# Fused attention, soft MoE and gated MLP: token logits as pairs of tiles, the turning of the combine weights elsewhere, the weight loads cut differently

## The diff under test

`logits`, `take_logits` and `sum_logits` work on 128 columns in place of 256. The groups 0 and 1 of 32 rows take the first tile of a pair, and 2 and 3 the second. Each adds two pieces of phi in two rounds (y), so there are eight products 128 wide in place of four 256 wide. One closing product with `pair_sum` (64 columns, new in the constants, which grow from 196 to 260 columns) takes the place of two.

`turn_c(0)` moves from behind the second product of expert 3 to behind that of expert 1. `turn_c(1)` stands behind that of expert 7, and `turn_c(2)` behind the transposes of the experts' sum, where `warm` products stood. Three banks take the place of bank 6, and the waits between the turns go. ACT's and DVE's parts follow. The order of w_in's pieces becomes 3, 0, 1, 2. The first half of w_out is loaded in two transfers of 1 MB, and the first four `round_w` wait for the first of them. In DVE's MLP loop, `place_g` moves from before `split_gated(s)` to behind it.

```diff
+        pair_sum = const[:, P + SL + QUAD + 4:P + SL + QUAD + 4 + 2 * SL]
...
-            for c in range(CH):
-                last = nc.tensor.matmul(ps[c * QUAD:(c + 1) * QUAD, 4 + u % 2, 0:2 * P], phi_sb[:, c, :],
-                                        x_t[:, b:b + 2, c, :], start=True, stop=True)
+            for y in range(2):
+                for j in range(NQ):
+                    c = 2 * (j % 2) + y
+                    last = nc.tensor.matmul(ps[j * QUAD:(j + 1) * QUAD, 4 + u % 2, 0:P], phi_sb[:, c, :],
+                                            x_t[:, b + j // 2, c, :], start=(y == 0), stop=(y == 1))
...
-            nc.scalar.copy(l_part[:, u % 2, :], ps[:, 4 + u % 2, 0:2 * P]).then_inc(lt_taken, 1)
+            nc.scalar.copy(l_part[:, u % 2, :], ps[:, 4 + u % 2, 0:P]).then_inc(lt_taken, 1)
...
+            elif n == WOUT0:
+                for y in range(2):
+                    eng.dma_start(slot[s][:, y * 4 * HD:(y + 1) * 4 * HD].rearrange("p (f n) -> p f n", n=HD),
+                                  wout_d[:, 4 * y:4 * y + 4, :]).then_inc((wout_first, w_got[s])[y], DMA)
...
-        TURNS = (3, 4, 5)
+        TURN_BANK = (6, 2, 3)
...
-                for tile in (2 * u, 2 * u + 1):
-                    last = nc.tensor.matmul(ps[:, 7, tile * SL:(tile + 1) * SL], l_part[:, u % 2, tile % 2 * P:(tile % 2 + 1) * P],
-                                            stack_i[:, :], start=True, stop=True)
-                last.then_inc(la_ready, 1)
+                nc.tensor.matmul(ps[:, 7, 2 * u * SL:2 * (u + 1) * SL], l_part[:, u % 2, :], pair_sum,
+                                 start=True, stop=True).then_inc(la_ready, 1)
...
-                if e in TURNS:
-                    turn_c(TURNS.index(e))
-            pe.wait_ge(ct_taken, len(TURNS))
-            warm(4, 3)
+                if e == 1:
+                    turn_c(0)
+            turn_c(1)
+            warm(4, 1)
+            pe.wait_ge(ct_taken, 1)
             pe.wait_ge(acc_taken, 1)
...
-            warm(4, 2)
+            turn_c(2)
...
-            in_order = (0, 1, 3, 2)
+            in_order = (3, 0, 1, 2)
...
+            pe.wait_ge(ct_taken, G)
             AHEAD = 3
...
-                got(act, WOUT0 + fi // 8)
+                if fi < 4:
+                    act.wait_ge(wout_first, DMA)
+                else:
+                    got(act, WOUT0 + fi // 8)
...
+                    split_gated(s)
                     if s + 1 < NQ:
                         place_g(nc.vector.tensor_copy, 1, s + 1).then_inc(g_placed[1], 1)
-                    split_gated(s)
```

More of the change, by code:

```diff
@@ L145, in kernel_program @@
         x_t = part(4 * HD).rearrange("p (b c s) -> p b c s", b=4, c=CH)
-        l_part = part(2 * 2 * P).rearrange("p (w n) -> p w n", w=2)
+        l_part = part(2 * P).rearrange("p (w n) -> p w n", w=2)
         at[0] = X_AT
@@ L220, in kernel_program @@
         win_last_got = sem("win_last_got")
+        wout_first = sem("wout_first")
         xt_ready = sem("xt_ready")
@@ L753, in turn_c @@
                     pe.wait_ge(c_ready, 1)
-                else:
-                    pe.wait_ge(ct_taken, n)
                 for t in range(4):
-                    last = nc.tensor.transpose(ps[:, 6, t * P:(t + 1) * P],
+                    last = nc.tensor.transpose(ps[:, TURN_BANK[n], t * P:(t + 1) * P],
                                                c_four[:, 4 * n + t, :], ident[:, :])
@@ L915, in take_hidden, with take_c @@
                 nc.scalar.copy(hid[:, e % 2, :], ps[:, e % 2, 0:HR]).then_inc(hid_taken, 1)
+            def take_c(n):
+                act.wait_ge(ct_ready, n + 1)
+                nc.scalar.copy(c_t[:, n * BANK:(n + 1) * BANK], ps[:, TURN_BANK[n], :]).then_inc(c_high, 1)
             take_hidden(0)
@@ L921, in _ @@
                     take_hidden(e + 2)
[L922 to L925, removed]
+                if e == 1:
+                    take_c(0)
             act.wait_ge(down_done, E)
             nc.scalar.copy(acc_sb, ps[:, 7, :]).then_inc(acc_taken, 1)
+            take_c(1)
+            take_c(2)
             act.wait_ge(g_steps, 1)
@@ L1073, in _, with low_c @@
                 .then_inc(slot_taken, 1)
+            def low_c(n):
+                dve.wait_ge(c_high, n + 1)
+                tail = c_t[2 * QUAD:P, n * BANK:(n + 1) * BANK]
+                nc.vector.tensor_tensor(tail, ps[2 * QUAD:P, TURN_BANK[n], :], tail, ALU.subtract).then_inc(ct_taken, 1)
             for e in range(E):
@@ L1084, in _ @@
                                           c_abs.unsqueeze(2).broadcast_to([P, NT, NQ, SL])).then_inc(c_ready, 1)
[L1085 to L1089, removed]
+                if e == 1:
+                    low_c(0)
             dve.wait_ge(out_t_ready, 1)
@@ L1092, in _ @@
                 .then_inc(out_t_taken, 1)
+            low_c(1)
+            low_c(2)
             dve.wait_ge(g_ready, 1)
@@ L1153, in laid_out @@
     quad = P // 4
-    consts = np.zeros((P, P + slots + quad + 4), np.float32)
+    consts = np.zeros((P, P + slots + quad + 4 + 2 * slots), np.float32)
     consts[:, 0:P] = np.eye(P)
@@ L1168, in laid_out @@
         consts[j * quad:(j + 1) * quad, at + 3] = 1.0 if j % 2 else -BIG
+        pair = at + 4 + j // 2 * slots
+        consts[j * quad:j * quad + slots, pair:pair + slots] = np.eye(slots)
     return {"qk": qk, "v": v.reshape(b, h, P, tiles * d), "consts": consts}
```

## What the kernel has to compute

```
mask   = bucket(q) == bucket(k)                 # 6 hash bits from q @ proj, k @ proj
attn   = softmax(where(mask, q @ k.T / 8, -1e9))
x      = attn @ v                               # (1536, 512)

logits = x @ phi                                # (1536, 32): 8 experts x 4 slots
d      = softmax(logits, over tokens)
slot_out[e] = relu((d.T @ x)[e] @ w1[e]) @ w2[e]  # 8 experts, 512 -> 1024 -> 512
c      = softmax(logits, over slots)
x      = c @ slot_out                           # (1536, 512)

h      = x @ w_in                               # 512 -> 2048
y      = (h * sigmoid(1.702 * h)) @ w_out       # 2048 -> 512
```

## Baseline

| | us |
|---|---|
| three timed executions | 471.39, 472.70, 472.74 (median 472.7) |
| the profiled execution, its own time | 473.01 |
| its span, first to last instruction | 471.2 |
| attention, to the first transpose of x | 0 to 253 |
| logits, to the first reduction | 258.9 to 270.1 |
| softmaxes and slot inputs | 270.1 to 278.7 |
| experts | 278.7 to 313.9 |
| from the experts to the first down product of the MLP | 313.9 to 326.4 |
| MLP | 326.4 to 471.2 |

### Profiler output for the unedited kernel

The page is one execution under the profiler, slowest core; times in us unless marked ns, Lnnn a source line. Parts: engine busy times, 40 slices in busy tenths (PEclk is TensorE's granted clock), DMA queues, the critical chain, the costliest instruction groups (busy, mean ns, idle before and its releaser), DMA issues.

```text
span 471.2 us, 8011 instructions
## 1 busy us (share of the span) xinstructions
PE 449.9 (95%) x2859; PEld 321.6 (68%) x2859; DVE 285.9 (61%) x611; ACT 234.8 (50%) x469; POOL 131.6 (28%) x101
## 2 busy tenths in 40 slices
PE   7799999999999999999999999988999999999997
PEld 5666666766666666766665764446788888888885
DVE  2776766776676766776573341117999486648661
ACT  5777667676677667676674430107433222222220
POOL 3467545764467445764300000000000000000000
PEclk9899999999999999999999999999999999999999
DMA  5543443445353543445354749994000200020002
GB/s 185 174 162 125 172 143 129 153 150 180 101 171 123 172 142 131 150 155 186 118 184 175 275 143 389 401 403 184 1 0 2 89 0 1 1 88 3 1 0 89
DMA packets 27496, 64.26 MB, mean 136 GB/s; under 512 B 2896, under 2 KB 6992, under 8 KB 26960
## 3 DMA queue, kind: packets, MB, share of 16 engines
q1 hardware_dynamic: 27184, 63.35, 38.0%
q10 hardware_dynamic: 288, 0.59, 0.4%
HBM read 57.84 MB, written 3.15 MB: 129 GB/s over the span
## 4 chain that ended last, share of the span: by engine, by line
PE 79%; DVE 14%; issue 2%; ACT 2%; DMA 1%; DVEq 0%; SPq 0%; ACTq 0%
PE ps L583 14%; PE ps L823 9%; PE ps L825 9%; PE ps L824 9%; PE ps L563 9%; PE ps L573 8%; DVE low_raw L968 7%; DVE arena L961 3%; PE ps L746 3%; PE ps L727 3%; PE ps L553 3%; PE ps L548 2%; PE ps L803 2%; DVE bits L978 2%; PE ps L652 1%
## 5 line engine op out<-in xcount | busy, mean ns | idle before, releaser
L968 DVE TENSOR_REDUCE low_raw<-ps 128x1 f32<-128x768 f32 x96 | 91.4, 952 | 70.5 <-PE ps L563 70.5
L844 ACT ACTIVATE arena<-ps,exp_bias,exp_scale 128x768 f32<-128x768 f32 x96 | 95.1, 991 | 34.7 <-DVE exp_bias L973 34.7
L573 PE MATMUL ps<-const,arena 128*128 128x128 f32 x576 | 88.2, 278 | 8.5 <-DVE arena L961 7.9
L563 PE MATMUL ps<-stack_b,stack_a 96*128 96x384 f32 (+1 forms) x384 | 93.0, 365 | 3.2 <-ACT arena L844 3.2
L563 PEld LDWEIGHTS ps<-stack_b,stack_a 96*128 96x128 f32 (+1 forms) x384 | 63.6, 192 | 31.1 <-ACT arena L844 20.1
L573 PEld LDWEIGHTS ps<-const,arena 128*128 128x128 f32 x576 | 68.6, 141 | 21.9 <-DVE arena L961 17.4
L838 ACT COPY arena<-ps 128x384 f32<-128x384 f32 x144 | 63.7, 479 | 38.0 <-PE ps L573 37.8
L823 PE MATMUL ps<-w_high,g_high 128*128 128x512 f32 x192 | 74.9, 390 | 1.6 <-DVE g_low L1118 1.5
L825 PE MATMUL ps<-w_high,g_low 128*128 128x512 f32 x192 | 74.7, 389 | 0.0
L824 PE MATMUL ps<-w_low,g_high 128*128 128x512 f32 x192 | 74.7, 389 | 0.0
L583 PE MATMUL ps<-arena 128*64 128x384 f32 x384 | 68.8, 494 | 0.0
(11 more groups left out here) (110 smaller groups left out, 417.5 us busy)
## 6 DMA issues: line engine op xcount, KB each, us to landing
ring_lo<-in_moe_w SPq DMA_DIRECT2D x6, 2048.0 KB, 12.0
ring_lo<-in_moe_w SPq DMA_DIRECT2D x12, 1024.0 KB, 5.5
arena<-in_qk SPq DMA_DIRECT2D x31, 384.0 KB, 3.4
arena<-in_moe_w SPq DMA_DIRECT2D x3, 2048.0 KB, 7.9
out<-ring_lo SPq DMA_DIRECT2D x12, 256.0 KB, 2.1
arena<-in_v SPq DMA_DIRECT2D x15, 192.0 KB, 2.3
x_sb<-in_moe_w SPq DMA_DIRECT2D x1, 2048.0 KB, 9.0
ring_lo<-in_moe_w_in SPq DMA_DIRECT2D x1, 2048.0 KB, 22.2
```

Source lines behind the costliest of these rows:

```text
L563: last = nc.tensor.matmul(s_ps[p % 2][:, c, :], a[r][0:used, rows], b[r][0:used, cols], start=(a is stack_a1), stop=(a is stack_a2))
L573: last = nc.tensor.transpose(ring[b][:, j * P:(j + 1) * P], probs[:, p % 2, kt * P:(kt + 1) * P], ident[:, :])
L844: nc.scalar.activation(probs[:, p % 2, :].rearrange("p (c s) -> p c s", c=2), s_ps[p % 2], ACT.Exp, bias=exp_bias[:, r, p:p + 1], scale=ex ...
L968: nc.vector.tensor_reduce(low, s_ps[p % 2], axis=AX.XY, op=ALU.min).then_inc(min_found, 1)
```

## Expected

PE was taken as the bound, busy for 95% of the span. Terms -1.3 - 2.65 + 0.05 - 0.65 + 0.1 = -4.45 us gave 468.6 from 473.0 and 468.3 from 472.7; forecast 468.5 us, range 467.3 to 471.0.

## On the chip

New time over old: 0.9921, so faster.

The changed kernel takes 468.84 us (median of 6, 467.77 to 469.45) against 472.26 us for the kernel before on the same chips. The ratio is 0.9921, with a 95% interval of 0.9908 to 0.9933. Run again it took 468.4 us, ratio 0.9923 (0.9909 to 0.9936). The forecast was 468.5 us.

A forecast was written before the change was run, and what follows sets the result against it.

The forecast's parts named there:

- Logits: Logits stage: fewer closing products -1.5, narrower products with phi +0.1, end of stage +0.1; together -1.3 us (from -1.6 to +1.3).
- the two ends: Logits, weight loads of the narrow products with phi: hidden, 0.1 us given back; not hidden at all, 2.6 us more.
- Turns: Turns of c between the experts: -0.72 us net for one turn fewer, -1.93 for the third turn's wait; together -2.65 us.
- Turns in the waits: Behind the experts: second turn covered by ACT's copy of the sum, third in place of two warm products; +0.05 us.
- Loads: Weight transfers for experts and MLP: all land in time, the split of w_out saves an otherwise lost 0.9 us; 0.
- the first rival: The loads bind: w_out's two transfers share the engines, both land near 320.2, ACT waits; 469.4 to 470.5 us, chance 0.12.
- DVE's order: MLP, place_g behind the first g_low: PE's first step 0.85 us sooner, of which -0.65 us is kept.
- that one starts where it starts before: MLP, DVE: the fourth g_low still starts at 334.48 us, because the third place_g now stands in front of it.
- Start: Kernel start: constants grow from 98 to 130 KB ahead of q and k in SP's queue; +0.1 us.
- the rival on the slow side: From the end of the experts until g, the clock falls as transposes replace warm products; 474.4 us, chance 0.03.
- The lower end of the range: Whole kernel: 467.3 us, with every term at its better end, from the median.

## Afterwards

### Why the prediction was right, and where it wasn't

**Logits, -1.3 forecast, -1.15 measured.** The row that I chose between the two ends held: a set's loads hide, and the pairs give back nothing in place of 0.1. The closing products saved less than the 0.25 us each that I took. The four ahead of the last pieces went from 1.01 + 0.37 + 0.56 to 0.59 + 0.17 + 0.36 us, 0.82 less, or 0.20 each: the row of 0.37 us for four records, which I had left out, already said that a product behind others costs under 0.25. The last pieces went from 1.12 to 0.82, 0.30 less where I had 0.5 - 0.1. The runs of this part alone show less than its trace does, which stays open.

**Turns, -2.65 forecast, -2.73 measured.** Right term by term: the chain shows 0.59 us and the 0.13 behind it for the one turn that is left, and the relus of experts 6 and 7 under products. The run with the turns one expert earlier shows the 1.2 us of the last one's wait by itself.

**Turns in the waits, +0.05 forecast, +0.01 measured.** A turn and one warm product fill the same wait as three warm ones did. No engine was late for the up products.

**Loads, 0 forecast.** w_out's first MB landed at 298.3 + 17.9 = 316.2 us, 1.5 us before ACT took it (1.8 forecast), the second 2.9 us later, so they didn't share the engines as the first rival had it. w1 of expert 7 landed 1.3 us before its use (1.6 forecast). Without the split 0.8 us would have been lost (0.9 forecast): a load can bind here, it does with the moved turns alone, and in the whole change the split prevents it.

**DVE's order, -0.65 forecast, -0.18 measured.** This is the step of the prediction that was mis-sized. Its sentence "that one starts where it starts before" took the 3.28 us per step from the old order. It counted rightly that three steps are long in place of two, but the new order costs 0.11 us more in each of them, so the fourth `g_low` started 0.37 us later than forecast, counted from the first up product. And PE's fourth step now begins behind a wait, which costs 0.08 to start again. That leaves 0.2 of the 0.65.

**Start, +0.1 forecast.** The two first profiles show nothing: the constants' landing took 3.4 us with 130 KB as with 98, and PE's first hash product began at 5.83 us in place of 5.87. Over all profiles the means of that start are 0.2 us apart (5.79 and 5.99), so the term may well be there; their ranges overlap, and it isn't settled.

**The clock** stayed at 1.00 through the experts and the MLP in the changed kernel, so the rival on the slow side didn't come. By the Trainium skill's rule that I had weighed (TensorE: Matmul & The Clock Gate, Part 4: PE-mode transpose) the turns could have let it fall. In the run without warm products it fell behind PE's idle time ahead of the MLP, and not at the turns. But the turns and the transposes of the sum last only about 2 us there, so this speaks against the rule weakly and doesn't refute it. The Trainium skill's rule on weight loads that I had weighed (TensorE: Matmul & The Clock Gate, The mechanism), that they overlap only where the row group differs, disagrees with the 0.57 and 0.58 us for pairs of 128 and of 64 columns. That section of the Trainium skill (TensorE: Matmul & The Clock Gate, The mechanism) also lets a load to the background weight buffer be pulled ahead of running products. These times would fit it, but no run here shows such a buffer.

**The sum.** The forecast of 468.5 us was 0.3 us off, but the gain was forecast at 4.2 us against the median before and 4.45 against the profiled execution, and is 3.4 by the medians and 4.05 behind the attention. Part of the nearness is luck: the first three executions of the kernel before had a median of 472.7, and six have 472.26. The lower end of the range is also lower than its terms give, which from the median come to about 467.7 and not 467.3.

### What to carry to other kernels

A helper step between two products of the busiest engine costs its own time where the next product is independent, and the whole round through the other engines where it isn't, so move the last one first. When PE gains in a stretch in which the DMA engines are saturated, work out the landing of the next load that is due and the slack against it, and split the load if only its first part is wanted. Moving work out of an engine's first round only shifts a wait if the same work still falls before its fourth: put it in rounds where that engine has time left. And when two orders of an engine's work look equal, compare them by start times in a trace, because what stands next to what can cost time of its own.

### What the runs showed that I had not expected

A weight load of 32 columns records 0.110 us, but with four column groups at work sets of four products and four loads followed each other every 0.056 us (sixteen products of 64 columns in 0.58 us). On DVE, in the MLP, an instruction that doesn't depend on the one ahead starts 0.08 us before that one ends where both work on all 128 partitions, and 0.03 after it where one of them is a 32-partition copy of `place_g`: 0.11 us for such a pair that an order breaks up. After a wait PE's first product of 512 columns takes 0.31 us to the next one, 0.08 more than in a stream.
